# A three-stage kernel as one program: the first token's expert started while the router still counts

**Profiler page.** How to read it: one execution, slowest core, us unless ns; L and a number is a source line. 1 busy time by engine, 2 the same in 40 slices (tenths; PEclk the granted TensorE clock), 3 DMA queues, 4 the chain that set the end, 5 groups by cost and what they waited for, 6 DMA issues and landing times. The chain is left out here.

```text
span 763.1 us, 12817 instructions
## 1 busy us (share of the span) xinstructions
PE 723.9 (95%) x4947; PEld 608.4 (80%) x4948; DVE 408.3 (53%) x687; ACT 309.0 (40%) x537; POOL 122.0 (16%) x150
## 2 busy tenths in 40 slices
PE   6999999999999999999999999997199999999995
PEld 5778888888888888878888888885089989998995
DVE  6987876756566566756565555452643222223221
ACT  4467664534454445434454446444241212112120
POOL 7410012222221022222222100000610000000000
PEclk9999999999999999999999999999589999999998
DMA  8885022101121112011010001001620120202011
GB/s 159 207 207 104 12 53 73 23 10 32 32 73 32 33 32 72 10 24 32 12 42 2 1 1 42 1 1 44 209 82 29 55 84 0 83 1 82 21 61 41
DMA packets 88316, 40.36 MB, mean 53 GB/s; under 512 B 77112, under 2 KB 84928, under 8 KB 88256
## 3 DMA queue, kind: packets, MB, share of 16 engines
q1 hardware_dynamic: 86400, 34.61, 18.0%
q10 hardware_dynamic: 1856, 4.93, 1.8%
HBM read 30.10 MB, written 9.44 MB: 52 GB/s over the span
## 5 line engine op out<-in xcount | busy, mean ns | idle before, releaser
L943 PE MATMUL x_ps<-g_p,wout_hi 128*128 128x512 f32 x576 | 182.4, 398 | 0.2 <-DVE g_p L721 0.2
L961 PE MATMUL h_ps<-x0T,win_hi 128*128 128x512 f32 x576 | 178.2, 391 | 1.0 <-DVE x0T L651 1.0
L506 ACT ACTIVATE above<-h_ps,minus_one 128x512 f32<-128x512 f32 x96 | 65.9, 687 | 170.4 <-DVE mid L734 169.3
L961 PEld LDWEIGHTS h_ps<-x0T,win_hi 128*128 128x128 f32 x576 | 107.5, 188 | 23.7 <-DVE x0T L651 1.2
L943 PEld LDWEIGHTS x_ps<-g_p,wout_hi 128*128 128x128 f32 x576 | 104.6, 188 | 22.2 <-issue 1.4
L1501 PE MATMUL ch_ps<-x_p,w_p 128*128 128x512 f32 x432 | 109.4, 401 | 11.9 <-DVE w_p L1567 11.9
L734 DVE TENSOR_SCALAR mid<-h_ps 128x512 f32<-128x512 f32 x96 | 66.2, 690 | 97.7 <-PE h_ps L961 97.2
L943 PE MATMUL x_ps<-g_p,wout_lo 128*128 128x512 f32 x288 | 112.6, 391 | 0.0
L961 PE MATMUL h_ps<-x0T,win_lo 128*128 128x512 f32 x288 | 112.1, 389 | 0.0
L746 DVE TENSOR_TENSOR mid<-mid,above 128x512 f32<-128x512 f32 x96 | 70.8, 737 | 70.3 <-ACT mid L507 70.3
L1490 PE MATMUL cy_ps<-w_p,h_p 128*128 128x384 f32 x576 | 107.7, 336 | 0.0
(11 more groups left out here) (214 smaller groups left out, 622.5 us busy)
## 6 DMA issues: line engine op xcount, KB each, us to landing
xr<-xT_scratch SPq DMA_DIRECT2D x8, 768.0 KB, 4.8
rkv<-in_v SPq DMA_DIRECT2D x24, 192.0 KB, 3.0
xT_scratch<-xbuf ACTq DMA_DIRECT2D x6, 768.0 KB, 3.4
out<-acc SPq DMA_DIRECT2D x12, 384.0 KB, 2.4
rkv<-in_r SPq DMA_DIRECT2D x20, 192.0 KB, 3.6
rkv<-in_k SPq DMA_DIRECT2D x20, 192.0 KB, 3.6
win_raw<-in_moe_w_in SPq DMA_DIRECT2D x48, 64.0 KB, 3.6
wout_raw<-in_moe_w_out SPq DMA_DIRECT2D x4, 768.0 KB, 7.6
```

Source lines behind the costliest of these rows:

```text
L506: raises(act.activation(above[:, f % 2], h_ps[f % 2][:, :], ACT.Relu, bias=minus_one[:, :]), "over")
L943: last = pe.matmul(x_ps[kk][:, :], (wout_hi, wout_lo)[a][:, f, cols], g_p[:, at % NG, b], start=(f == 0 and n == 0), stop=(f == NF1 - 1 an ...
L961: last = pe.matmul(h_ps[f % 2][:, :], (win_hi, win_lo)[a][:, f // QF, kk, cols], x0T[:, c % 2, b, kk], start=(kk == 0 and n == 0), stop=(k ...
```

**Timings so far.**

| quantity | value |
|---|---|
| time, median of 3 runs | 763.57 us (762.97 to 764.27) |
| profiled execution: span | 763.1 us |
| TensorE (PE) busy | 723.9 us, 95% |
| VectorE (DVE) busy | 408.3 us, 53% |
| ScalarE (ACT) busy | 309.0 us, 40% |
| GpSimd (POOL) busy | 122.0 us, 16% |
| feed-forward step, VectorE: clamp, sum, low half | 690, 737, 753 ns |
| feed-forward step, ScalarE: above, square, high half | 687, 712, 632 ns |
| chain that ended last | PE 27%, of it 13% up and 13% down matmuls of the expert; DVE 2% |

**Reference program.**

```python
# attention: r, k, v are (4, 8, 768, 48)
for t in range(S):
    cur = np.einsum('bhd,bhe->bhde', u[None] * kt, vt)
    y[:, :, t] = np.einsum('bhd,bhde->bhe', rt, state + cur)
    state = w[None, :, :, None] * state + np.einsum('bhd,bhe->bhde', kt, vt)
...
# feed-forward: x is (3072, 384), w_in (384, 2048), w_out (2048, 384)
h = x @ w_in
g = np.where(h >= 1, h, np.where(h <= -1, 0.0, (h + 1) ** 2 / 4.0))
x = g @ w_out
...
# experts: expert_emb (8, 384), w1 (8, 384, 1024), w2 (8, 1024, 384)
xn = x / (np.linalg.norm(x, axis=-1, keepdims=True) + 1e-06)
en = expert_emb / (np.linalg.norm(expert_emb, axis=-1, keepdims=True) + 1e-06)
logits = xn @ en.T / tau
expert_idx = np.argmax(logits, axis=1)
gate_w = softmax(logits)[np.arange(N), expert_idx]
for e in range(E):
    mask = expert_idx == e
    if not mask.any():
        continue
    h = np.maximum(x[mask] @ w1[e], 0.0)
    out[mask] = gate_w[mask, None] * (h @ w2[e])
```

**Change tried.** The three stages give their five streams as functions, and one block calls them in turn, so that no block ends between them. The buffers of the expert stage lie over those of the feed-forward that are free by then. In chunk 2 VectorE works out the expert of the first token. SyncE loads that expert's weights in the last feed-forward chunk, and ScalarE and VectorE split the first five of eight pieces and x of chunk 0 there. The first expert chunk is written out as `lead_chunk`: its steps are woven with the last two down blocks, the last logits, and the router's counting and listing. This expert is always run over chunk 0; after that its chunks go by the counts as before, and the other experts stand behind one branch. The four additions of a chunk wait for their own tile's matmuls (`y_done`), where they all waited for the last one. The general path is fitted to this with meeting points of its engines inside its branch.

The diff is shown without regard to indentation, and cut to its core.

```diff
-        stage_ab(nc, consts, r, k, v, w, u, w_in, w_out, emb, tau, xT_dram, en_t, norm_col, logits, wide)
-        stage_general(nc, consts, r, k, v, w, u, w_in, w_out, y_dram, xT_dram, en_t, norm_col, logits[:, TPC:, :], wide)
-        stage_rc(nc, consts, w1, w2, xT_dram, logits[:, TPC:, :], out)
+        a = stage_ab(nc, stack, consts, r, k, v, w, u, w_in, w_out, emb, tau, xT_dram)
+        g = stage_general(nc, stack, consts, a, r, k, v, w, u, w_in, w_out, y_dram, xT_dram)
+        x = stage_rc(nc, stack, consts, a, w1, w2, xT_dram, out)
+        with nc.Block() as block:
+            @block.sync
+            def _(sp):
+                a.sync(sp)
+                x.sync_ahead(sp)
+                g.sync(sp, x)
+                x.sync(sp)
+            @block.gpsimd
+            def _(pool):
+                a.gpsimd(pool)
+                x.gpsimd(pool)
 ...
+            @block.tensor
+            def _(pe):
+                a.tensor(pe, x)
+                g.tensor(pe)
+                x.tensor(pe)
 ...
+    def first_expert(eng, link):
+        lg, top, got = logits[0:1, TPC, 0:E], lead_1[:, 0:1], lead_1[:, 1:2]
+        lead, own, others = lead_1[:, 2:3], lead_8[:, 1], lead_8[:, 2]
+        link(eng.tensor_reduce(top, lg, AX.X, ALU.max))
+        link(eng.scalar_tensor_tensor(lead_8[:, 0], lg, top, rank[0:1, :], ALU.is_ge, ALU.mult))
+        link(eng.tensor_reduce(got, lead_8[:, 0], AX.X, ALU.max))
+        link(eng.tensor_scalar(got, got, 1.0, -1.0, ALU.max, ALU.mult))
+        link(eng.tensor_scalar(lead, got, float(E), None, ALU.add))
+        link(eng.tensor_copy(lead_i[:, :], lead))
+        link(eng.tensor_scalar(own, number[:, :], lead, None, ALU.is_equal))
+        link(eng.tensor_scalar(others, own, -1.0, 1.0, ALU.mult, ALU.add))
 ...
-                x_rows(NC - 1)
-                for kk in range(KD):
-                    square_x(NC - 1, kk)
-                act.wait_ge(xT_stored, NC * 16)
+                if c == NC - 1:
+                    x.scalar_ahead(act, f)
 ...
+                if c == 2 and f == LEAD_AT:
+                    lead_first()
+                if c == NC - 1:
+                    x.vector_ahead(dve, f)
         g_low(NC - 1, NF1 - 1)
-                logits_t(NC - 1)
-                logits_out(NC - 1)
+        p.logits_t, p.logits_out = logits_t, logits_out
 ...
-                down(NC - 1, NF1 - 2)
-                down(NC - 1, NF1 - 1)
-                make_logits(NC - 1, summed=False)
-                wait(pe, "lt_sb", NC - 1)
-                turn_logits(NC - 1)
 ...
     def if_wide(eng, body):
+        eng.wait_ge(a.wide_known, a.wide_at)
         with eng.If_cmp(eng.to_reg(eng.value_load(wide[0:1, 0:1], min_val=0, max_val=1)), 0, "IS_GT"):
             body()
 ...
+        eng.wait_ge(listed_done, 3)
+        e = lead(eng)
+        one(0, e, 1, 1, False)
+        with eng.Fori(1, NC // 2) as m:
+            for par in range(2):
+                one(0, e, m * 2 + par, par, False)
+        others(eng, expert)
 ...
+    def others(eng, body):
+        n_others = eng.value_load(n_listed[0:1, 0:1], min_val=0, max_val=E)
+        with eng.If_cmp(eng.to_reg(n_others), 0, "IS_GT"):
+            with eng.Fori(1, E) as k:
+                with eng.If_cmp(eng.to_reg(n_others - (k - 1)), 0, "IS_GT"):
+                    body(k, eng.value_load(order[0:1, bass.ds(k - 1, 1)], min_val=0, max_val=E - 1))
 ...
+    def sync_ahead(sp):
+        sp.wait_ge(a.lead_ready, 1)
+        e = lead(sp)
+        for q in range(NPIECE // 2):
+            a.wait(sp, "h_done", LAST1, 4 * q + 4)
+            for p in (2 * q, 2 * q + 1):
+                sp.dma_start(raw[:, p], piece_source(e, p)).then_inc(w_loaded[p], 16)
+            if q < 2:
+                sp.wait_ge(a.xT_stored, (q + 1) * 16)
+                load_x(sp, q).then_inc(x_loaded[q], 16)
 ...
+        for c in range(NC):
+            sp.wait_ge(a.xT_stored, min(c + 3, NC) * 16)
+            pass_on(0, c)
+            if c == 0:
+                sp.wait_ge(last_ready, 1)
+                sp.wait_ge(listed_done, 3)
+            store(0, e, c)
+        others(sp, expert)
         sp.wait_ge(stored, N // (2 * P) * 16)
 ...
+        a.wait(pool, "g_used", LAST1)
+        pool.memset(acc[:, :, :], 0.0).then_inc(cleared, 1)
 ...
+    def scalar_ahead(act, f):
+        if f == 0:
+            for n in ("x_hi", "h_hi", "w_hi"):
+                T[n].start(act)
+        if f in (6, 7):
+            act_w_hi(act, 0, f - 6)
+        if f == 8:
             act.wait_ge(x_loaded[0], 16)
-                for kk in range(KD):
-                    x_hi(0, 0, 0, kk)
-                act.wait_ge(scaled, 1)
-                act.activation(diff[:, :, :], diff[:, :, :], ACT.Exp).then_inc(exped, 1)
+        if 8 <= f < 8 + KD:
+            raises(act.activation(x_p[:, 0, 0, f - 8], xr[:, 0, f - 8], ACT.Copy), "x_hi")
+        if f in (11, 12, 14):
+            act_w_hi(act, 0, (11, 12, 14).index(f) + 2)
 ...
+        def lead_chunk():
+            for f in range(NF2):
+                if f < NH:
+                    a.wait(act, "g_used", LAST1, NF1 - NH + f + 1)
+                h_hi(0, f)
+                if f == 0:
+                    act_w_hi(act, 0, 5)
+                if f == 1:
+                    a.x_rows(NC - 1)
+                    for kk in range(KD):
+                        a.square_x(NC - 1, kk)
+                if f in (2, 3):
+                    act_w_hi(act, 0, f + 4)
+                if f == 2:
+                    next_loaded(0, 0, 0)
+                if 2 <= f < 2 + KD:
+                    act_x_hi(act, None, 1, 1, f - 2)
+                if f == 4:
+                    a.wait(act, "l_out", NC - 1)
+                    act.activation(root[:, :], logits[:, :, E], ACT.Sqrt).then_inc(rooted, 1)
+                if f == 6:
+                    act.wait_ge(scaled, 1)
+                    act.activation(diff[:, :, :], diff[:, :, :], ACT.Exp).then_inc(exped, 1)
 ...
+        def free_bank(t):
+            if t < 2:
+                a.wait(pe, "over", LAST1)
+                a.wait(pe, "clamped", LAST1)
+            else:
+                a.wait(pe, "x_out", LAST1, t - 1)
+        def lead_chunk():
+            wait(pe, "x_lo", 0, KD)
+            up(0, 0, 0, 0, True)
+            a.down(LAST1, NF1 - 2)
+            up(0, 0, 1, 0, True)
+            a.down(LAST1, NF1 - 1)
+            down(0, 0, 0, True, before_tile=free_bank)
+            up(0, 0, 2, 0, True)
+            a.make_logits(LAST1, summed=False)
+            down(0, 1, 0, True)
+            a.wait(pe, "lt_sb", LAST1)
+            a.turn_logits(LAST1)
+            for f in range(3, NF2):
+                up(0, 0, f, 0, True)
+                down(0, f - 1, 0, True)
+                if f == 3:
+                    pe.wait_ge(hotted, 1)
+                    pe.matmul(c_ps[0:1, 0:NTILE * E], ones[:, 0:1], hot[:, :, :].rearrange("p t e -> p (t e)"),
+                              start=True, stop=True).then_inc(counted, 1)
+            down(0, NF2 - 1, 0, True)
+        lead_chunk()
+        chunks(pe, ("h_done", "h_used", "y_done"), chunk, lambda *_: None)
 ...
+    def vector_ahead(dve, f):
 ...
+        if f in (7, 8):
+            dve_w_lo(dve, 0, f - 7)
+        if 9 <= f < 9 + KD:
+            dve_x_lo(dve, 0, 0, f - 9)
+        if f in (12, 13, 15):
+            dve_w_lo(dve, 0, (12, 13, 15).index(f) + 2)
 ...
+        def add_tiles(i, e, c):
+            for t in range(TPC):
+                if t < TPC - 1:
+                    wait(dve, "y_done", i, t + 1)
+                else:
                     wait(dve, "h_used", i, NF2)
 ...
+        def lead_chunk():
+            for f in range(NF2):
+                h_lo(0, f)
+                if f == 0:
+                    dve_w_lo(dve, 0, 5)
+                if f in (2, 3):
+                    dve_w_lo(dve, 0, f + 4)
+                if 2 <= f < 2 + KD:
+                    dve_x_lo(dve, 1, 1, f - 2)
+                if f == 2:
+                    a.logits_t(NC - 1)
+                    a.logits_out(NC - 1)
+                    a.wait(dve, "l_out", NC - 1)
+                    choices()
+                if f == 4:
+                    listing()
+                if f == 5:
+                    shifted()
+            gating()
+            dve.wait_ge(cleared, 1)
+            add_tiles(0, lead(dve), 0)
 ...
```

More of the change, by code:

```diff
@@ L91, in norm_from_root, with stage_ab @@
     link(dve.reciprocal(inv, tmp))
-def stage_ab(nc, consts, r, k, v, w, u, w_in, w_out, emb, tau, xT_dram, en_t, norm_col, logits, wide):
+def stage_ab(nc, stack, consts, r, k, v, w, u, w_in, w_out, emb, tau, xT_dram):
     ident, ones = consts
@@ new lines, in sem, with pb, flat @@
+    def sem(name):
+        return stack.enter_context(nc.semaphore(name))
+    def pb(name):
+        return stack.enter_context(nc.psum_tensor(name, [P, 512], FP32))
+    def flat(a):
+        return a.rearrange("p h d -> p (h d)")
```

(246 more changed lines are left out.)

2390 lines of the change are left out of this document (1136 added, 1254 removed).

**After the run.** The kernel now needs 3.4% less time.

The kernel takes 737.12 us (median of 4 runs, 736.71 to 739.36) where the kernel before takes 763.86 us in the same runs. The ratio is 0.9659, with a 95% interval of 0.9647 to 0.9671: 26.7 us less. In the two profiled executions the spans are 763.1 and 734.8 us, 28.3 us apart. Of these, 1.0 us had come up before the last feed-forward blocks, where the two kernels do the same work (the third to last down block of the feed-forward starts at 520.12 us and at 519.10 us), so it belongs to the single executions and not to the change. Two other profiles of kernels that are the kernel before up to that place have the block at 518.79 and 518.07 us.

What follows compares the result with a forecast made beforehand. TensorE was taken as the bound, busy without a gap outside its start and the hand-over to the experts. Sum: 763.6 - 24.7 - 2.0 + 2.5 = 739.4; forecast 739 us, 8 times in 10 between 734 and 746.

Steps and rivals of the forecast that it cites:

- The waits: Hand-over from second feed-forward part to experts: TensorE stands still for 20.75 of 26 us, all on the path setting the end.
- The border between the programs: Between the feed-forward's last logits and the router's first instruction; the forecast gave it no size of its own.
- The 2.9 us at the first expert blocks: First two up blocks of the expert: 7.08 us where one later costs 2.08 us, 2.9 us lost to lower clock.
- The 1 us for logits below full clock: Logits at the end of the first stage: said to run below full clock, about 1 us lost.
- The end: End of the kernel: 2.0 us saved, 1.6 us by additions moved ahead of the last block, a little by loops.
- The term of the loops: End of the kernel: loops no longer walked were to save a little on top of the additions' 1.6 us.
- The additions: End of the kernel: three of four additions, 2.19 us together, move ahead of the last block, saving 1.6 us.
- What it adds: Added cost: splits, choice of the expert, branches over the general path and VectorE's serial lists, 2.5 us of stalls together.
- The splits in the last feed-forward chunk: Five weight pieces and one x chunk on ScalarE and VectorE: under 1 us per 4.1 us step, so they fit.
- The lists of the router: VectorE's serial lists, which may hold up one or two blocks; counted within the 2.5 us of stalls.
- the forecast's way to the other side: Splits and lists stall TensorE block after block, clock falls in first expert chunk: 772 us, held unlikely; slower given 0.04.
- the main term: Hand-over from feed-forward to expert: standstill, lower clock at first expert blocks and slow logits, about 24.7 us gained.

**Why the prediction was right.**

The forecast was 739 us, between 734 and 746; measured were 737.1 us. The main cause is the one it named: before, TensorE stood still at the hand-over from the feed-forward part to the expert, for 20.6 us in four waits, and then ran its first two expert blocks at half clock. After, its only wait there is 0.9 us. Measured between the same two places of the work, the hand-over shrank from 67.4 to 43.5 us, by 23.9 us; the whole kernel gained 26.7 us.

**The waits, forecast as 20.75 us.** Right. The runs show what they were made of. With the expert's blocks put back behind the router's list, but weights loaded and split early, the kernel took 747.6 us. With the blocks woven in, but the load begun only when the last up block was done, it took 749.9 us. With both put back, and only the one program, the branch at the end and the earlier additions kept, it took 753.6 us. From there the early load alone gives 5.9 us, the weave alone 3.7 us (of which a part may be the load, which its run began 18 us earlier than this one's), and both together 16.5 us. Together they give far more than the two alone: the first up block waits for whichever of list, load and split comes last.

**The border between the programs.** The forecast counted it inside the waits and did not say what it is. In the kernel before, 5.6 us passed from the last logits to the router's first instruction, and 0.2 us pass in the run that keeps only the one program and the changes at the end. Of the 5.6 us, 2.9 us were one branch of TensorE over the general path: leaving TensorE's part of that path out of the kernel before made it 3.8 us faster, since its two first expert blocks were 1.2 us shorter too. The branch takes TensorE 3.4 us there, and the other engines 0.05 to 0.07 us. It takes 3.66 us in the kernel after too. But there it begins at 517.9 us, while queued matmuls last until 521.3 us, so that TensorE stands still for only 0.9 us, 0.3 us of it inside the branch:

```profile
...
L1154 PEldq COMPARE_BRANCH  x1: 3656/3656/3656, 517.9 to 517.9; - x1
...
L1154 ACTq COMPARE_BRANCH  x1: 58/58/58, 522.9 to 522.9; - x1
...
```

The Trainium skill, page "Runtime: NRT & Kernel Launch", section "Instruction fetch mechanics", says that a taken branch whose target lies outside what the sequencer holds forces a fetch by DMA before it can go on. The traces agree as far as they go: inside that branch one 16 KB packet of an instruction queue moves, at about 519 us, and one such packet of the same queue moves inside the 3.4 us branch of the kernel before. With TensorE's part of the general path left out, that queue moves none from 520 to 550 us. That the fetch is what takes the time was not tried by itself.

**The clock, forecast as 2.9 us and 1 us.** The 2.9 us at the first expert blocks were right: with 40 matmuls of no use in the gap of the kernel before, its two first up blocks took 4.23 us in place of 7.08 us, and the kernel 761.5 us in place of 763.6 us. The 1 us for logits below full clock was wrong. The windows of the kernel before show the full clock there; it fell only after TensorE had stood still (window, TensorE's busy us, granted clock):

```profile
...
528.00:530.00 2.00, 1.19 (x24) 1.00 0.84 344
530.00:532.00 2.00, 0.42 (x5) 1.00 0.13 49
532.00:534.00 2.00, 0.00 (x0) 0.85 0.07 20
...
558.00:560.00 2.00, 2.00 (x13) 1.00 0.04 8
...
```

The logits did take less, for another reason. Before, they stood alone on TensorE, from 526.77 to 530.84 us, 4.1 us, of which 1.1 us are waits counted above; their two groups of 24 matmuls took 1.18 and 1.47 us, since each part of them came only when ScalarE had copied or squared a piece. Woven in, the pieces were there when the groups came, and the two took 1.45 us together (535.05 to 536.50). That is 1.2 us less. That it comes close to the forecast's 1 us is luck, since the reason given for it was wrong.

**The end, forecast as 2.0 us, of which 1.6 us for additions and "a little" for the loops.** The term of the loops was too small. The additions gave 1.6 us, and after the last addition the span ends 2.5 us sooner. That was SyncE, which walked the loop over the experts one after the other until 762.9 us, 3.4 us after the last data had landed. And the branch around the loop is worth far more in the new program than it was in the old: with the loop walked, the kernel took 747.9 us, 10.8 us more. TensorE was in that walk from 729.1 to 745.6 us, 11.0 us of it in two jumps over the loop's body, of 3.82 and 7.18 us. The kernel after still has one such branch of 3.88 us on TensorE there, from 729.0 us on, but it is over before the last store has landed.

**What it adds, forecast as 2.5 us of stalls.** It was 1.7 us: 0.9 us at the branch over the general path, and 0.8 us in the later expert chunks, each of which takes 33.59 us where it took 33.43 us (five of them). That second part is small and steady, and its cause is open (in the two runs without the weave a chunk takes 33.51 us). The splits in the last feed-forward chunk cost TensorE nothing: VectorE had about 2.1 us of work in a step of 4.1 us, and the 0.7 to 1.0 us more fit. The lists of the router, said to hold up a block or two, held up none. So the forecast's way to the other side, stalls in block after block with a low clock in the first expert chunk, 772 us in all, shows nowhere: the clock stays at full from the start of that chunk to the last matmuls.

By terms: the waits went from 20.6 to 0.9 us, which with 2.9 us of clock and 1.2 us at the logits makes up the 23.9 us of the hand-over. These, with 1.6 and 2.5 us at the end and less 0.8 us in the chunks, are 27.2 us in the traces; the medians say 26.7 us. The forecast's terms were 24.7, 2.0 and minus 2.5 us, that is 24.2 us. It fell 2.5 us short of the medians and 3.0 us short of the traces' sum: the end was sized 2.1 us too small and the stalls 0.8 us too large, and the main term was right.

**What to carry to other kernels.**

At a hand-over between two stages, list what the next stage's first matmul waits for (the decision, the data, their conversion, the border itself) and move all of it ahead of the last work of the stage before: moving one alone gave 3.7 to 5.9 us here, both gave 16.5 us. Read the branch rows of TensorE's queue: put a branch over code that isn't run where many matmuls are still queued, or at the very end under the stores, and put one branch around a loop that will skip every round. What stands behind the last useful instruction, such as a loop of empty rounds, is time as well; the DRAIN rows of the last block tell whose it is.

**What the runs showed that was not expected.**

The first jump over the general path or over the other experts took TensorE's queue 3.4 to 3.9 us, where the same kind of instruction takes 0.08 to 0.43 us elsewhere in its loops. When the loop over the other experts was walked, the first round's jump over its body took 3.82 us, the second round's 7.18 us, and the five later ones 0.2 us each, though the body was never run. On ScalarE, VectorE and SyncE the same jumps took 0.05 to 0.07 us. The Trainium skill, page "Advanced Engine Details and Errata", section "Control Flow Timing", gives about 108 ns for a compare-and-branch; the loop's branches of TensorE in the kernel before take about twice that, 208 ns in the median, those of the other engines about half of the page's figure, and the long jumps over thirty times as much. Why the second round took longer than the first stays open; what the trace shows is that one 16 KB packet of the instruction queue moves inside the jump of 3.82 us and three inside that of 7.18 us (queue, packets, MB, share of 16 engines; first the 3.82 us jump, then the other):

```profile
...
q8 instruction: 1, 0.02, 2.3%
...
q8 instruction: 3, 0.05, 3.3%
...
```

Keeping TensorE busy with 40 useless matmuls made an otherwise unchanged kernel 2.0 us faster. The loads that ran beside the first expert blocks (355 GB/s from 550 to 552 us, 389 GB/s from 552 to 554 us) did not slow them much: nine up matmuls took 2.1 us there, as they do later.
